# The last routed slot of a top-1 MoE: its h turned inside the product ahead and split into buffers of its own, with grouped and nested conditions for slots that are missing

## What was changed

1. GpSimd's `store_slots` tests groups of 5 slots first, and the single slots only in a group that has any to store.
2. VectorE's loop over the optional slots, with one condition in each turn, becomes straight code of conditions nested in one another, so that the first missing slot leaves all of them at once.
3. TensorE's second product of slot last-1 has the last slot's h transposes in its middle (after 4 of 8 chunks) instead of behind its end.
4. The last slot's h is split into `last_hi` and `last_lo`, which lie over the first two pieces of `raw`; VectorE does this split before it scales y of slot last-1, and waits for the first two low parts of the last expert's weights before it.

```diff
+    GROUP = 5
...
+    (last_hi, last_lo), end = at(raw_at, ("last_hi", (P, NF2, P), F32R), ("last_lo", (P, NF2, P), F32R))
+    assert end <= raw_at + 4 * 2 * PC
...
-                for s in range(EARLY, SLOTS):
-                    with pool.If(begin <= s):
-                        with pool.If(released > s + 1):
-                            store_slot(s)
+                for a in range(EARLY, SLOTS, GROUP):
+                    z = min(a + GROUP, SLOTS)
+                    with pool.If(begin < z):
+                        with pool.If(released > a + 1):
+                            for s in range(a, z):
+                                with pool.If(begin <= s):
+                                    with pool.If(released > s + 1):
+                                        store_slot(s)
...
-            def split_h(s):
+            def split_h(s, to_hi=hT_hi, to_lo=hT_lo):
...
-            with dve.Fori(FULL - 1, SLOTS - 1) as s:
-                with dve.If(s < last_slot):
+            def slots_from(s):
+
+                with dve.If(last_slot > s):
                     slot(s)
-            slot(last_slot, last=True)
+                    if s + 1 < SLOTS - 1:
+                        slots_from(s + 1)
+
+            slots_from(FULL - 1)
+            relu_h(last_slot)
+            dve.wait_ge(lo_split, NFP + (E - 1) * NEP + 2)
+            split_h(last_slot, last_hi, last_lo)
+            scale_y(last_slot - 1)
             scale_y(last_slot)
...
-            def ex_second(s, e):
+            def ex_second(s, e, t_hi=hT_hi, t_lo=hT_lo, turn=None):
                 need(pe, slot_scaled, s)
                 pe.wait_ge(lo_split, e * NEP + (NFP + NEP))
                 for c in range(NF2):
                     if c % (NF2 // 2) == 0:
                         pe.wait_ge(ex_hsplit, s * 2 + c // (NF2 // 2) + 1)
+                    if turn is not None and c == NF2 // 2:
+                        ex_transpose_h(turn)
...
-            ex_second(last_slot - 1, expert_of(last_slot - 1))
-            ex_transpose_h(last_slot)
-            ex_second(last_slot, expert_of(last_slot))
+            ex_second(last_slot - 1, expert_of(last_slot - 1), turn=last_slot)
+            ex_second(last_slot, expert_of(last_slot), last_hi, last_lo)
```

More of the change, by code:

```diff
@@ L1246, in split_h @@
                     dve.wait_ge(ex_hT, s * 2 + n + 1)
-                    hi = hT_hi[:, n * four:(n + 1) * four, :].rearrange("p c t -> p (c t)")
+                    hi = to_hi[:, n * four:(n + 1) * four, :].rearrange("p c t -> p (c t)")
                     dve.tensor_copy(hi, src[:, :]).then_inc(ex_hhi, 1)
                     dve.wait_ge(ex_hhi, s * 2 + n + 1)
-                    dve.tensor_tensor(hT_lo[:, n * four:(n + 1) * four, :].rearrange("p c t -> p (c t)"), src[:, :],
+                    dve.tensor_tensor(to_lo[:, n * four:(n + 1) * four, :].rearrange("p c t -> p (c t)"), src[:, :],
                                       hi.bitcast(F32), ALU.subtract).then_inc(ex_hsplit, 1)
@@ L1261, in scale_y, with slot @@
                                   meta[:, bass.ds(s, 1), 0:1].rearrange("p a n -> p (a n)"), None, ALU.mult).then_inc(slot_scaled, 1)
-            def slot(s, first=False, last=False):
+            def slot(s, first=False):
                 relu_h(s)
@@ L1266, in slot @@
                     take_turned(2, bank_o)
-                if not last:
-                    split_x(s + 1)
+                split_x(s + 1)
                 if not first:
@@ L1564, in ex_second @@
                         pe.wait_ge(ex_hsplit, s * 2 + c // (NF2 // 2) + 1)
+                    if turn is not None and c == NF2 // 2:
+                        ex_transpose_h(turn)
                     hi, lo = 2 * W1C + c * DM, 2 * W1C + W2C + c * DM
-                    for n, (part, col) in enumerate(((hT_hi, hi), (hT_hi, lo), (hT_lo, hi))):
+                    for n, (part, col) in enumerate(((t_hi, hi), (t_hi, lo), (t_lo, hi))):
                         ins = pe.matmul(bank_o[0][:, 0:DM], part[:, c, :], weights(e, col, DM),
```

## What the kernel has to compute

```python
# x: 3072 x 320, w1: 8 x 320 x 1024, w2: 8 x 1024 x 320
logits = x @ w_gate
expert_idx = np.argmax(logits, axis=1)
...
for e in range(E):
    mask = expert_idx == e
    xe = x[mask]
    h = np.maximum(xe @ w1[e], 0.0)
    ye = h @ w2[e]
    out[mask] = gate_w[mask, None] * ye
```

## The kernel as it stood

| | |
|---|---|
| time, median of 3 runs | 818.84 us (817.6 to 818.84) |
| the profiled execution | 816.46 us, span 814.7 us |
| mean granted TensorE clock | 0.991 |
| busy: PE, PEld, DVE, ACT, POOL | 96%, 88%, 73%, 31%, 53% |
| 780.0 to 793.6 us: PE busy | 13.60 of 13.60 us |
| 793.6 to 808.3 us: PE busy | 8.44 of 14.70 us |
| 808.3 to 814.7 us: PE, DVE, ACT, POOL busy | 0 us |
| last indirect store starts | at 807.32 us, for 0.97 us |

### Its profile

How to read it: one execution, slowest core, us unless ns; L and a number is a source line. 1 busy time by engine, 2 the same in 40 slices (tenths; PEclk the granted TensorE clock), 3 DMA queues, 4 the chain that set the end, 5 groups by cost and what they waited for, 6 DMA issues and landing times.

```text
span 814.7 us, 16676 instructions
## 1 busy us (share of the span) xinstructions
PE 778.1 (96%) x5166; PEld 720.1 (88%) x5167; DVE 591.2 (73%) x1364; ACT 253.3 (31%) x520; POOL 429.8 (53%) x588
## 2 busy tenths in 40 slices
PE   8989889999999999999999999998999999999994
PEld 7669889899999999999999999998889998999983
DVE  5856556886887887787788678576976767677672
ACT  3234326235235335235334323454000112021330
POOL 3538766644655655545646544256300355347792
PEclk9999999999999999999999999999999999999999
DMA  9966863333333333233333400545320062516650
GB/s 181 194 136 132 203 143 60 59 60 59 68 57 71 66 63 58 61 59 67 82 59 59 88 1 2 197 116 149 109 67 21 22 216 71 148 36 185 187 149 24
DMA packets 154676, 77.02 MB, mean 95 GB/s; under 512 B 108047, under 2 KB 148495, under 8 KB 154608
## 3 DMA queue, kind: packets, MB, share of 16 engines
q1 hardware_dynamic: 142416, 50.17, 29.9%
q10 hardware_dynamic: 9120, 17.30, 7.5%
q0 software_dynamic: 3072, 8.68, 2.9%
HBM read 64.20 MB, written 13.18 MB: 95 GB/s over the span
## 4 chain that ended last, share of the span: by engine, by line
PE 42%; issue 23%; DVE 18%; POOL 10%; ACT 4%; POOLq 2%; DVEq 0%; ACTq 0%
PE bank_h L1318 11%; PE bank_o L1464 10%; PE bank_b L1376 5%; POOL expert_w L553 5%; DVE terms L958 3%; PE bank_o L1324 3%; PE bank_c L1381 2%; DVE g L890 2%; PE bank_o L1567 2%; PE bank_c L1368 2%; DVE state L1110 2%; DVE decay L1040 1%; POOL g_lo L629 1%; DVE probs L1047 1%; PE bank_h L1542 1%
## 5 line engine op out<-in xcount | busy, mean ns | idle before, releaser
L629 POOL TENSOR_TENSOR g_lo<-g,g_hi 128x128 fp32r<-128x128 f32 x333 | 183.7, 579 | 146.5 <-ACT g_hi L708 146.4
L553 POOL TENSOR_TENSOR expert_w<-raw,expert_w 128x1024 fp32r<-128x1024 f32 (+2 forms) x48 | 105.1, 2214 | 110.9 <-ACT expert_w L679 109.9
L708 ACT CAST g_hi<-g 128x384 fp32r<-128x384 f32 x128 | 66.2, 517 | 251.5 <-DVE g L890 231.3
L1464 PE MATMUL bank_o<-wout_hi,g_hi 128*128 128x320 f32 x384 | 128.8, 335 | 10.9 <-POOL g_lo L629 9.7
L1464 PE MATMUL bank_o<-wout_hi,g_lo 128*128 128x320 f32 x384 | 120.0, 312 | 0.0
L1464 PE MATMUL bank_o<-wout_lo,g_hi 128*128 128x320 f32 x384 | 119.6, 311 | 0.0
L1567 PE MATMUL bank_o<-expert_w,hT_hi 128*128 (+1 forms) x448 | 101.4, 314 | 4.7 <-DVE hT_lo L1250 2.9
L679 ACT CAST expert_w<-raw 128x1024 fp32r<-128x1024 f32 (+2 forms) x48 | 44.1, 980 | 186.3 <-PE bank_h L1546 126.5
L890 DVE TENSOR_TENSOR g<-relu 128x384 f32<-128x384 f32 x128 | 79.0, 618 | 13.4 <-ACT relu L787 10.3
L1464 PEld LDWEIGHTS bank_o<-wout_hi,g_hi 128*128 128x128 f32 x384 | 73.3, 191 | 16.6 <-POOL g_lo L629 12.3
L958 DVE SCALAR_TENSOR_TENSOR terms<-x,gate_cols 128x320 f32<-128x320 f32 x144 | 81.7, 618 | 0.0
(11 more groups left out here) (266 smaller groups left out, 1605.4 us busy)
## 6 DMA issues: line engine op xcount, KB each, us to landing
forget_bc<-forget_rows SPq DMA_DIRECT2D x48, 256.0 KB, 4.5
raw<-in_moe_w_dram ACTq DMA_DIRECT2D x12, 512.0 KB, 3.7
raw<-in_moe_w_dram ACTq DMA_DIRECT2D x12, 480.0 KB, 7.0
ex_x<-regions SPq DMA_DIRECT2D x28, 192.0 KB, 2.3
q_in<-in_q_dram SPq DMA_DIRECT2D x24, 160.0 KB, 3.2
k_in<-in_k_dram SPq DMA_DIRECT2D x24, 160.0 KB, 3.9
v_in<-in_v_dram SPq DMA_DIRECT2D x24, 160.0 KB, 4.3
o_in<-in_o_gate_dram SPq DMA_DIRECT2D x24, 160.0 KB, 4.3
```

What stands on the lines that cost most here:

```text
L553: ins = pool.tensor_tensor(lo[:, here], raw[0:rows, slot, here], hi[0:rows, here].bitcast(F32), ALU.subtract)
L629: ins = pool.tensor_tensor(g_lo[:, r, here], g[:, s, here], g_hi[:, r, here].bitcast(F32), ALU.subtract)
L708: act.copy(g_hi[:, r, :], g[:, s, :]).then_inc(ghi_ready, 1)
L1464: ins = pe.matmul(bank_o[j][:, 0:DM], part[:, r, t], w[:, f, :], start=(f == 0 and n == 0), stop=(f == NF - 1 and n == 2))
```

## Expected

TensorE was taken to bound the routed part until 793.6 us, so only the tail could move. From a level of 817.6 to 818.84, -0.5 us and a little for GpSimd's end gave 817.9 us, range 815.2 to 820.4.

## On the chip

Run time stayed within half a per cent, down by 0.2%.

The changed kernel took 816.69 us (median of 20 runs, 815.7 to 818.66) beside 818.63 us for the kernel before (20 runs, 816.99 to 820.31): ratio 0.998, 95% interval 0.9973 to 0.9987, a gain of 1.1 to 2.2 us. The two profiled executions hide the gain: their own times are 816.74 us after and 816.46 us before, with spans of 815.0 and 814.7 us. The profiled execution of before was a short draw of its kernel, under the lowest of the 20 timed runs.

The account below looks back on a forecast made before the run.

Parts of the forecast that it names:

- Earlier splits by GpSimd would wait for ScalarE, so the product of slot last-1 still starts where it did: TensorE's second product of slot last-1: GpSimd's low parts follow ScalarE's casts at 789.05, so its start stays at 795.43 us.
- Transposes in the middle and own buffers bring the last product 0.4 to 0.5 us closer: TensorE's last product: transposes from 797.2, split until about 800.6, then y's scaling; start at 801.4 instead of 801.85 us.
- The long jump out of VectorE's nested conditions: VectorE before the last relu: leaving the nest holds it 6 us, last product 3 us later, 821.5 us; slower overall 0.20.
- GpSimd's stand ahead of a late store may shrink, for 1 or 2 us at the very end: GpSimd's store at 805.21 came after 6.01 us of issue, which may shrink or fall elsewhere, for 1 or 2 us.

## Looking back

### Why the prediction was right in its time and wrong about the cause

The main cause of the gain is the grouped conditions of GpSimd's stores. With them alone the kernel took 816.84 us beside 818.51 us for the kernel before (ratio 0.9983, 0.997 to 0.9995), and with all of the change but them 818.05 us (ratio 0.9997, 0.998 to 1.0013). They act in two ways. In traces at the high clock the tail, from the transposes of slot last-1 to the end, is 0.5 us shorter, and its road is shown below. The rest comes with fewer long executions at a lower granted clock, and why these become fewer stays open.

The prediction said 817.9 us in a range of 815.2 to 820.4, measured were 816.69 us and a ratio of 0.998. It forecast a gain of 0.5 us from the last slot's overlap and only a little from the stores; measured was 1.9 us, most of it from the stores. That the time still fell into the range is owed to the range's 5.2 us, and so in good part to luck.

- **"Earlier splits by GpSimd would wait for ScalarE, so the product of slot last-1 still starts where it did": this step failed.** GpSimd's parts of w2 do wait for ScalarE, for 1.24 us in the changed kernel. But the parts of w1 ahead of them don't, and TensorE's instruction queue needed the third of them. That part was ready 1.15 us behind the start of slot last-1's transposes in the kernel before, and 0.02 us behind it with grouped stores, because GpSimd had fewer conditions to step over between its splits. Only with that part ready could the queue go on to its seven conditions for missing slots; grouping let it start them 0.5 us sooner, and the product followed 5.0 to 5.1 us behind the first of them in both. The stand of TensorE, its idle time ahead of that product, fell from 1.83 to 1.38 us, and the tail from those transposes to the end from 25.85 to 25.35 us with grouping alone. With GpSimd's parts made 0.84 us later in the changed kernel the stand went from 1.37 back to 1.55 us. The idle row ahead of the product named GpSimd's low parts as releaser, and the prediction took that for the product's own wait; the time was the queue's stepping, held up by an earlier wait for GpSimd.

- **The prediction took the tail from one trace and did not see that it has two lengths.** The trace of before had the high clock all through the tail. A second trace of the same kernel had the transposes of slot last-1 at the same time (788.81 beside 788.85 us) and a tail 1.54 us longer: behind a stand of 1.85 us the granted clock was 0.56 between 797 and 800 us. With everything but grouping, a stand of 1.83 us was followed by 0.54. Among five traces without grouping these two have it; among five with it and with stands of 1.37 to 1.55 us none has. The mean clocks of the timed runs point to this as most of the gain. Of 93 runs of the kernel before, 57 had a mean clock under 0.989 and a median span of 817.1 us, the other 36 one of 815.3 us. Of 56 runs with grouped stores (alone, with the nested conditions, or in the whole change) only 17 lie under 0.989, with 816.0 us, and the other 39 have 814.9 us. So at the high clock the two differ by 0.4 us, and what remains of the 1.9 us goes with rarer and shorter stretches at the lower clock. None of these 56 runs took over 819 us, but 29 of 113 of the kernel before did. These runs were not traced, so where in them the clock was low is not shown. That the shorter stand is the reason isn't shown either: with the stores ungrouped and the stand cut to 0.64 us by idle matmuls, 4 of 12 runs still took over 819 us (ratio 0.9994, 0.9978 to 1.0009).

- **"Transposes in the middle and own buffers bring the last product 0.4 to 0.5 us closer": right in mechanism, half in size.** It starts 6.19 us behind the one ahead instead of 6.42, so 0.23 us. The transposes (1.86 us behind the product's start, forecast 1.8) and the split (2.73 us, forecast 2.7) came as put. The term that was too small is the end of it: the scaling of y of slot last-1 ended at 801.72 us and the product started at 802.14, 0.42 us later, where the sum had counted 0.1 us. In the medians this gain can't be told from noise (816.69 us with it; 816.74 us with grouped stores and nested conditions but without it).

- **The long jump out of VectorE's nested conditions**, which might have held VectorE for 6 us, was the strongest way to slower. It didn't come: ahead of the last relu VectorE stood for 0.99 us, and TensorE's first product is what it waited for (before the change: 3.52 us of its own queue). But the mechanism exists. With TensorE's conditions nested in the same manner, its one exit branch took 3.37 us, about as long as the seven conditions that it replaced, and the kernel took 817.63 us beside 817.53.

- **"GpSimd's stand ahead of a late store may shrink, for 1 or 2 us at the very end"**: it shrank from 6.01 us of its own stepping to a wait of 3.01 us for y, and moved nothing at the end. The last scaling ends at 806.53 us before and at 806.81 after, and the last store starts 0.79 us behind it in both (807.32 and 807.60), because it waits for y of the last slot either way.

### What to carry to other kernels

An engine that "only stores" still has a queue that must step through its conditions before it gets to the work that others wait for; count the missing cases times the measured time from one to the next (here 0.23 us on GpSimd and 0.57 us on TensorE, far more than the branches alone), and test groups first. An idle row names the last semaphore, not the reason: where a product starts later than its named releaser allows, look at the engine's own queue between the last matmul handed over and the next. Before you forecast a change of a microsecond or two from a trace, find a fixed row that both kernels share and compare the stretch behind it, and have more than one trace of the kernel before. The median can move by more than any one trace shows, when the change makes long executions rarer.

### What the runs showed of the hardware that was not expected

- TensorE's queue runs some 3 us ahead of its array (queue entries of the last first product done at 790.2 us, its matmuls until 793.6), and the wait in the queue at 790.0 us came out as a longer stand of the array only from 793.6 us on, with seven conditions in between. The Trainium skill, "TensorE: Matmul & The Clock Gate", section "Architectural detail: the array is 16× 32×32, not 1× 128×128", gives TensorE an engine queue of 64 entries and ScalarE, VectorE and GpSimd one of 8. A lead of 3 us goes with a deep queue, but no run here counts the entries.
- The branch past a missing slot took TensorE's queue 208 ns and the whole step from one such condition to the next 0.57 us (seven from 790.4 to 793.8 us); for optional slots that exist the same branch took 68 to 77 ns. GpSimd's branches took 34 and 50 ns and the step of one slot about 0.23 us. The Trainium skill, "Advanced Engine Details and Errata", section "Control Flow Timing", states about 108 ns for a compare-and-branch; here the measured numbers of both engines decide.
- One far branch on TensorE took 3367 ns, at the exit of nested conditions around straight code.
- Stands of 1.83 and 1.85 us with a busy TensorE before and behind were followed by a stretch that was mostly at 1.2 GHz in two traces (granted clock 0.54 and 0.56 over 3 us) and, at 1.83 us, by none in a third; it cost 1.5 us.
- A VectorE operation with two operands in SBUF and one element per partition took 7.46 us in a kernel whose GpSimd ran splits back to back, and ended with them (798.98 and 798.96 us). In the kernel before the same operation took 0.74 us and ended at 790.02 us, one of GpSimd's splits at 790.01; in the changed kernel, with GpSimd idle, it took 0.16 us. The Trainium skill, "SBUF — State Buffer", section "Who interferes with whom", says that a VectorE instruction with two SBUF inputs contends with a GpSimd instruction that reads SBUF, and calls the shared port pair an exclusive lock. The traces agree, and in the longest case the block outlasted a series of GpSimd's instructions, not only the one that was running.
